# Two of eight chunks by ordinary products, six by seven products, and part of the splitting moved from GpSimd to VectorE

## What was changed

Of each of the last six tiles' eight chunks the first two are made in the ordinary way, with whole rows of the tile, and six with seven products. The sums of weight blocks are made for six chunks and not eight. In the last batch (`u >= Y_FIRST`) ScalarE copies one of a unit's two PSUM accumulators to SBUF, VectorE adds the other to give the float32 `y_raw`, ScalarE rounds that, and VectorE takes the rest; GpSimd no longer adds `y_hi` and `y_lo`. The rests of the last batch's first rows (`rest_first`) and of the token sums (`rest_t`) go from GpSimd to VectorE. The tiles' two halves are both 252 tokens wide in the middle tile, overlapping by two. The load schedule of the last batch is that of the other batches, `t_hi` and `t_lo` have one buffer and not two, and `part2` has a PSUM bank of its own except in the last tile.

```diff
-GROUP_AT = (1, 3, 5, 7)
+PLAIN = 2
+SEVENS = CHUNKS - PLAIN
+GROUP_AT = (3, 7, 11)
+Y_FIRST = 2 * 8 * (FIRST // 3)
+Y_RING = 4 * 2 * NA
...
+def seven(n):
+    return n % CHUNKS >= PLAIN
...
+def y_unit(f, m):
+    u = i_unit(f, m - 1)
+    return u if u is not None and u >= Y_FIRST else None
...
         def second_ps(n):
-            return h_ps[:, (n + 1) % 2, :]
+            return work_ps[:, 2, :] if double(n)[0] < TILES - 1 else h_ps[:, (n + 1) % 2, :]
...
+            def whole_row(n, r):
...
+                (chain_free if r else fifth_free)(n)
+                ps = (chain_ps if r else fifth_ps)(n)[:, 0:size]
+                for h in range(DH):
+                    hi, lo = (t[:, w, h, r * P:(r + 1) * P] for t in (win_hi, win_lo))
+                    yh, yl = y_hi[:, h, at:at + size], y_lo[:, h, at:at + size]
+                    mm = product(ps, [(hi, yh), (hi, yl), (lo, yh)], first=h == 0, last=h == DH - 1)
+                mm.then_inc(whole_mm, 1)
...
             for n in range(DOUBLES):
                 f, w = double(n)
+                if not seven(n):
+                    whole_row(n, 1)
+                    if n >= 1 and seven(n - 1):
+                        part3(n - 1)
+                    before(n, 0)
+                    before(n, 1)
+                    back_at(f, 2 * w)
+                    whole_row(n, 0)
+                    behind(n, 0)
+                    behind(n, 1)
+                    back_at(f, 2 * w + 1)
+                    continue
...
             def split_y(u):
                 act.wait_ge(back_mm, i_at(u) + 1)
+                if u >= Y_FIRST:
+                    act.wait_ge(y_whole, u - Y_FIRST)
+                    act.activation(y_apart, i_views(u)[1], ACT.Copy).then_inc(y_moved, 1)
+                    return
...
+            def round_y(u):
+                act.wait_ge(y_whole, u - Y_FIRST + 1)
+                y_wait(act, u)
+                act.activation(y_place(y_hi, u), y_raw_place(u), ACT.Copy).then_inc(y_hi_done, 1)
...
             def keep_part(n, k):
-                half = half_of(double(n)[0]) if k in (1, 2) else LEFT
+                if not seven(n):
+                    return
...
+            def add_y(u):
+                dve.wait_ge(y_moved, u - Y_FIRST + 1)
...
+                dve.tensor_tensor(y_raw_place(u), i_views(u)[0], y_apart, ALU.add).then_inc(y_whole, 1)
...
             def sum_top(n, b):
...
+                if not seven(n):
+                    return
...
             def sum_under(n):
-                half = half_of(double(n)[0])
+                if not seven(n):
+                    return
...
+            def rest_t(f):
+                half = halves_of(f)[3]
+                dve.wait_ge(t_hi_done, f - FIRST + 1)
+                rest(t_lo[:, :, 0:half], t_raw[:, :, 0:half], t_hi[:, :, 0:half]).then_inc(t_lo_done, 1)
+
+            def back_work(f, m):
+                y_work(f, m)
+                v = i_bpair(f, m - 2)
+                if v is not None:
+                    rest_first(v)
+                if f >= FIRST and m == 3:
+                    rest_t(f)
...
         def _(pool):
...
-            def rest_first(v):
-
-                pool.wait_ge(back_lo_done, v + 1)
-                rest(back_hi[ROWS:P, v % 2, :], back_raw[ROWS:P, :], back_hi[ROWS:P, v % 2, :]).then_inc(back_part_done, 1)
-                pool.wait_ge(back_part_done, v - HEAD_V + 1)
...
             def make_t(f):
...
-                pool.tensor_tensor(y_raw[:, :, 0:size], y_hi[:, :, at:at + size].bitcast(F32),
-                                   y_lo[:, :, at:at + size].bitcast(F32), ALU.add).then_inc(y_whole, 1)
-                pool.wait_ge(y_whole, k + 1)
-                b11, b12, b21, b22 = (y_raw[:, h, b * LEFT:b * LEFT + half] for h in range(DH) for b in range(2))
+                b11, b12, b21, b22 = (y_part_of(f, h, b) for h in range(DH) for b in range(2))
...
-            def rest_t(f):
-                half, k = half_of(f), f - FIRST
-                pool.wait_ge(t_hi_done, k + 1)
-                if k >= 2:
-                    pool.wait_ge(part_mm, 6 * CHUNKS * (k - 1))
-                rest(t_lo[:, f % 2, :, 0:half], t_raw[:, :, 0:half], t_hi[:, f % 2, :, 0:half]).then_inc(t_lo_done, 1)
-                pool.wait_ge(t_lo_done, k + 1)
...
+                    if f >= FIRST and m == 0:
+                        make_t(f)
```

More of the change, by code:

```diff
@@ L77, with halves_of, sevens, plains @@
 DOUBLES = (TILES - FIRST) * CHUNKS
-GROUP_AT = (1, 3, 5, 7)
[L81 to L108, removed]
+PLAIN = 2
[3 more added lines that the diff above has]
+Y_RING = 4 * 2 * NA
 LEFT = 250
-def half_of(f):
-    return TILE_AT[f % 3][1] - LEFT
+def halves_of(f):
+    at, size = TILE_AT[f % 3]
+    skip = 2 if f % 3 == 1 else 0
+    return at - skip, at + LEFT, skip, size - LEFT
 def double(n):
     return FIRST + n // CHUNKS, n % CHUNKS
-def part_at(n, name):
[L126 to L136, removed]
+def seven(n):
+    return n % CHUNKS >= PLAIN
+def sevens(n):
+    return n // CHUNKS * SEVENS + max(0, n % CHUNKS - PLAIN)
+def plains(n):
+    return n // CHUNKS * PLAIN + min(PLAIN, n % CHUNKS)
+def part_at(n, name):
+    return 6 * sevens(n) + "165724".index(name) + 1
 def s_unit(f, m):
@@ L346, in mixer_kernel @@
             sem(n) for n in ("w_loaded", "s_made", "s_step", "s_hi_done", "s_lo_done"))
-        y_whole, t_made, t_hi_done, t_lo_done = (sem(n) for n in ("y_whole", "t_made", "t_hi_done", "t_lo_done"))
+        y_moved, y_whole, t_made, t_hi_done, t_lo_done = (
+            sem(n) for n in ("y_moved", "y_whole", "t_made", "t_hi_done", "t_lo_done"))
         dft_loaded, idft_loaded, mixw_loaded, bias_loaded, slope_loaded = (
@@ L460, in y_wait, with y_raw_place, y_part_of @@
             if tiles > FIRST:
-                eng.wait_ge(part_mm, 6 * CHUNKS * (tiles - FIRST))
-                eng.wait_ge(three_mm, CHUNKS * (tiles - FIRST))
+                eng.wait_ge(part_mm, 6 * SEVENS * (tiles - FIRST))
+                eng.wait_ge(three_mm, SEVENS * (tiles - FIRST))
             elif tiles > 0:
                 eng.wait_ge(h_mm, STEPS * tiles)
+        def y_raw_place(u):
+            at = u // 2 % 4 * 2 * NA
+            return y_raw[:, u % 2, at:at + 2 * NA].rearrange("p (b a) -> p b a", b=2)
+        y_apart = y_more[:, :].rearrange("p (b a) -> p b a", b=2)
+        def y_part_of(f, h, b):
+            at, half = halves_of(f)[b] % Y_RING, halves_of(f)[3]
+            return y_raw[:, h, at:at + half]
         def chain_ps(n):
@@ L687, in _ @@
                         load_back(v)
-                    if f == FIRST - 1 and m + 1 in GROUP_AT:
-                        load_w(GROUP_AT.index(m + 1))
+                    if f == FIRST - 1 and m + 2 in GROUP_AT:
+                        load_w(GROUP_AT.index(m + 2))
                     if f == 0 and m == 0:
@@ L814, in inverse1 @@
                     pe.wait_ge(lo_zero, 1)
[L815 removed]
+                if u > Y_FIRST:
+                    pe.wait_ge(y_whole, u - Y_FIRST)
+                elif u >= I_HEAD:
                     pe.wait_ge(y_lo_done, u)
@@ L899, in part @@
                 f, w = double(n)
-                at, half = TILE_AT[f % 3][0], half_of(f)
+                first, second, _, half = halves_of(f)
                 s = {"5": 0, "6": 1, "7": 2, "3": 3}.get(name)
@@ L905, in part @@
                 else:
-                    hi, lo = (t[:, w, s, :] for t in (s_hi, s_lo))
+                    hi, lo = (t[:, w - PLAIN, s, :] for t in (s_hi, s_lo))
                 t = {"5": 0, "6": 1, "7": 2, "4": 3}.get(name)
                 if t is None:
-                    h, b = {"1": (0, 0), "2": (1, 0), "3": (1, 1)}[name]
-                    yh, yl = (y[:, h, at + b * LEFT:at + b * LEFT + half] for y in (y_hi, y_lo))
+                    h, at = {"1": (0, first), "2": (1, first), "3": (1, second)}[name]
+                    yh, yl = (y[:, h, at:at + half] for y in (y_hi, y_lo))
                 else:
-                    yh, yl = (y[:, f % 2, t, 0:half] for y in (t_hi, t_lo))
+                    yh, yl = (y[:, t, 0:half] for y in (t_hi, t_lo))
                 place = (chain_ps(n) if name in "1674" else second_ps(n) if name == "2" else fifth_ps(n))[:, 0:half]
@@ L916, in part, with chain_free @@
                 mm.then_inc(three_mm if name == "3" else part_mm, 1)
[L918 to L921, removed]
+            def chain_free(n):
                 if n == 0:
                     pe.wait_ge(g_done, FIRST * STEPS - 1)
-                else:
-                    pe.wait_ge(c11_done, n)
+                elif n == 1:
+                    pe.wait_ge(g_done, FIRST * STEPS)
+                elif seven(n - 2):
+                    pe.wait_ge(kept_done, 4 * sevens(n - 2) + 4)
+                else:
+                    pe.wait_ge(bent_row[1], n - 1)
+                if seven(n - 1) and double(n - 1)[0] == TILES - 1:
+                    pe.wait_ge(c11_done, sevens(n))
@@ new lines, in fifth_free @@
+            def fifth_free(n):
```

(170 more changed lines are left out.)

101 lines of the change are left out of this document (32 added, 69 removed).

## The computation

```python
X = np.fft.rfft(x, axis=1)
Yr = Xr @ w_r - Xi @ w_i + b_r
Yi = Xr @ w_i + Xi @ w_r + b_i
# soft threshold of Yr, Yi by 0.01
y = np.fft.irfft(Y, n=3008, axis=1)            # (4, 3008, 256)
h = y.reshape(12032, 256) @ w_in               # (12032, 2048)
g = np.maximum(h, 0) + alpha * np.minimum(h, 0)
out = g @ w_out                                # (12032, 256)
```

## Baseline

| what | before |
|---|---|
| median of the runs | 1394.93 us (lowest 1394.68) |
| the profiled execution's own time | 1396.5 us |
| its span in the trace | 1394.7 us |
| PE / DVE / ACT / POOL busy | 1362.1 / 1104.7 / 849.1 / 406.3 us |
| PE busy from 400 to 1030 us | 630.0 of 630 us |
| PE busy from 1030 to 1100 us | 64.80 of 70 us |
| PE busy from 1100 to 1200 us | 92.40 of 100 us |
| PE busy from 1300 to 1350 us | 48.95 of 50 us |
| PE waits from 970 us on, for `g_lo` of DVE | 8.9 us in 14 waits |
| the same, for `kept` of ACT | 7.2 us in 13 waits |

### Its profile

How to read it: one execution, slowest core, us unless ns; L and a number is a source line. 1 busy time by engine, 2 the same in 40 slices (tenths; PEclk the granted TensorE clock), 3 DMA queues, 4 the chain that set the end, 5 groups by cost and what they waited for, 6 DMA issues and landing times.

```text
span 1394.7 us, 23821 instructions
## 1 busy us (share of the span) xinstructions
PE 1362.1 (98%) x7462; PEld 1171.9 (84%) x7462; DVE 1104.7 (79%) x2026; ACT 849.1 (61%) x1917; POOL 406.3 (29%) x457
## 2 busy tenths in 40 slices
PE   9999999999999999999999999999999899998998
PEld 5998888888888888888888888888887777887888
DVE  7878689898766678888866768989867788887876
ACT  4876556666444566665544555755645666676675
POOL 3535423332003322332201422323314323213100
PEclk9999999999999999999999999999999999999999
DMA  8745523232123432232211532323213201101000
GB/s 268 208 141 179 148 60 80 64 91 64 43 47 85 125 90 83 63 93 70 54 44 37 150 92 60 86 69 80 69 42 95 54 19 38 39 12 39 15 16 16
DMA packets 173264, 109.05 MB, mean 78 GB/s; under 512 B 109359, under 2 KB 147931, under 8 KB 173139
## 3 DMA queue, kind: packets, MB, share of 16 engines
q1 hardware_dynamic: 170457, 103.78, 27.8%
q10 hardware_dynamic: 2409, 3.62, 0.7%
q0 software_dynamic: 272, 0.13, 0.0%
HBM read 69.98 MB, written 37.49 MB: 77 GB/s over the span
## 4 chain that ended last, share of the span: by engine, by line
PE 88%; DVE 5%; ACT 3%; issue 2%; DMA 1%; SPq 0%; POOL 0%; DVEq 0%; ACTq 0%; POOLq 0%
PE out_ps L710 37%; PE h_ps L710 33%; PE work_ps L710 13%; DVE g_lo L1482 2%; PE work_ps L823 2%; PE work_ps L755 2%; DVE g_raw L1694 1%; PE work_ps L825 1%; PE work_ps L756 1%; ACT g_hi L1312 1%; ACT under L1281 1%; DMA inv_sb<-inv_scratch 0%; DVE x_hi L1490 0%; DVE turned L1648 0%; DVE x_lo L1482 0%
## 5 line engine op out<-in xcount | busy, mean ns | idle before, releaser
L1256 ACT ACTIVATE rows<-h_ps 128x502 f32<-128x502 f32 (+1 forms) x288 | 168.7, 586 | 356.2 <-PE h_ps L710 356.1
L1586 DVE SCALAR_TENSOR_TENSOR g_raw<-rows,keep,h_ps 128x502 f32<-128x502 f32 (+1 forms) x288 | 210.2, 732 | 162.9 <-ACT rows L1256 160.7
L1482 DVE TENSOR_TENSOR g_lo<-g_raw,g_hi 128x502 fp32r<-128x502 f32 (+1 forms) x384 | 289.4, 754 | 19.2 <-ACT g_hi L1312 18.0
L710 PE MATMUL out_ps<-g_hi,wout_hi 128*128 128x502 f32 (+1 forms) x736 | 294.3, 400 | 9.2 <-DVE g_lo L1482 8.6
L710 PE MATMUL out_ps<-g_hi,wout_lo 128*128 128x502 f32 (+1 forms) x736 | 287.6, 391 | 0.0
L710 PE MATMUL out_ps<-g_lo,wout_hi 128*128 128x502 f32 (+1 forms) x736 | 286.9, 390 | 0.0
L710 PE MATMUL h_ps<-y_hi,win_hi 128*128 128x502 f32 (+3 forms) x672 | 252.8, 376 | 1.5 <-DVE top L1665 1.1
L710 PE MATMUL h_ps<-y_lo,win_hi 128*128 128x502 f32 (+3 forms) x672 | 251.7, 375 | 0.0
L710 PE MATMUL h_ps<-y_hi,win_lo 128*128 128x502 f32 (+3 forms) x672 | 251.1, 374 | 0.0
L1265 ACT ACTIVATE g_hi<-g_raw 128x502 fp32r<-128x502 f32 (+1 forms) x288 | 177.8, 617 | 5.3 <-DVE g_raw L1586 5.0
L710 PEld LDWEIGHTS out_ps<-g_hi,wout_lo 128*128 128x128 f32 x736 | 139.3, 189 | 28.7
(11 more groups left out here) (243 smaller groups left out, 2892.2 us busy)
## 6 DMA issues: line engine op xcount, KB each, us to landing
pair_raw<-fwd_scratch SPq DMA_DIRECT2D x96, 128.0 KB, 2.3
rows<-inv_scratch SPq DMA_DIRECT2D x61, 192.0 KB, 2.5
table<-in_twiddles_dram SPq DMA_DIRECT2D x28, 384.0 KB, 3.5
inv_scratch<-inv_sb SPq DMA_DIRECT2D x36, 256.0 KB, 2.2
x_raw<-in_x_dram SPq DMA_DIRECT2D x56, 160.0 KB
fwd_scratch<-staging SPq DMA_DIRECT2D x46, 192.0 KB, 2.2
inv_sb<-inv_scratch SPq DMA_DIRECT2D x122, 64.0 KB, 2.4
out_dram<-turned SPq DMA_DIRECT2D x120, 40.0 KB, 1.8
```

Source lines behind the costliest of these rows:

```text
L710: mm = pe.matmul(ps, lhs, rhs, start=(first and n == 0), stop=(last and n == len(terms) - 1), **kw)
L1256: act.activation(negpart[:, q % 2, 0:size], h_ps[:, q % 2, 0:size], ACT.Relu, scale=-1.0).then_inc(negpart_done, 1)
L1482: return dve.tensor_tensor(dst, whole, hi.bitcast(F32), ALU.subtract)
L1586: dve.scalar_tensor_tensor(g_raw[:, q % 2, 0:size], negpart[:, q % 2, 0:size], keep[:, m:m + 1], h_ps[:, q % 2, 0:size], ALU.mult, ALU.add ...
```

## Measured

Run time went down by 1.5%.

The kernel takes 1373.59 us after the change (1373.53 to 1373.67), against 1395.0 us before in the same runs: a ratio of 0.9847, 95% interval 0.9828 to 0.9867. The profiled execution took 1373.67 us, its span in the trace is 1371.8 us, 22.9 us shorter. One of the four executions of the kernel before (1986.0 us) and one of the nine of the kernel with two ordinary chunks alone (6491.2 us) ran far longer than all others and stand outside the ratios.

A forecast was written before the change was run, and what follows sets the result against it. The prediction took TensorE as the bound, with gaps only in the last six tiles: 1394.9 us less 14 us of gaps plus 3.3 us of added products, near 1385 us, range 1378 to 1394.

The forecast's parts named there:

- The size of the gaps: From 1030 to 1350 us PE lacks 23 us in four stretches; 12 to 16 us of it were expected to go.
- The cause: From 1030 to 1350 us, VectorE is slowed or kept from its operands while GpSimd runs, delaying TensorE; 23 us of gaps.
- The cost of the ordinary chunks: In 12 chunks, four whole-tile products take 2.72 us against 2.45 for seven products: 0.27 us more each, 3.3 us in all.
- All gaps put down to GpSimd's work: TensorE has no gaps outside the last six tiles; the 23 us from 1030 to 1350 us come with GpSimd's work.
- The way to the other side: In chunks carrying a unit, fuller ScalarE and VectorE work stalls TensorE as often as before: gaps stay 23 us, total 1398 us.

The follow-up runs named there:

- two ordinary chunks alone: Kernel before, with each late tile's first two chunks made by whole rows, part2's own bank and halves of 252, GpSimd's work left: 1389.4 us, ratio 0.9966.
- the moves alone: Kernel before, with rests of rows, token sums and last-batch y off GpSimd, part2's own bank, halves of 252; seven products throughout, old schedule: 1382.14 us, ratio 0.9912.
- both, old schedule: Kernel after the change, but with the last batch's loads, units, token sums, weight-sum steps and two token buffers as before: 1380.29 us, ratio 0.9888.

## Review

### Why the prediction was wrong: right cause, too small a gap

The prediction said 1385 us, 1378 to 1394, from 14 us of removed gaps less 3.3 us of added products. Measured: 1373.6 us, twice the forecast gain. The main cause of the gain, VectorE held up by GpSimd's work, was forecast and is shown: with some 45 us of this work moved off GpSimd, all chunks still made by seven products and the old load schedule, the kernel took 1382.1 us against 1394.7 before, 12.6 of the 21 us. The size of the gaps and one of their sources were not forecast.

**The cause: VectorE was held up while GpSimd read SBUF. Right, and shown.** With 43 us of additions on GpSimd that nobody reads, put into the kernel after the change, the time rose from 1373.6 to 1400.9 us, and a 0.7 us rest of VectorE lasted 2.69 us beside a 2.81 us addition. With memsets in their place, which only write SBUF, it was 1371.6 us, so it is not GpSimd's running as such, as the prediction put it, but its reading. The kernel with the moves alone (1382.1 us, seven products in every chunk) also has a PSUM bank of its own for one block product (`part2`) and both halves of the middle tile 252 tokens wide; these two were not tried by themselves, but a kernel with them, two ordinary chunks a tile and GpSimd's work left in place still waited 6.9 us for `g_lo`, against 1.5 us with the moves.

**The cost of the ordinary chunks, 0.27 us each and 3.3 us in all. In line with the trace.** In the kernel after, the three matmuls of a whole-tile product start 0.69 us before the next three (0.68 was taken). The sums in the table of this section close with 3.3 us.

**The size of the gaps, 23 us, of which 14 were to go. This is the step that failed: counted from start to start the gaps were 40.5 us, and 26.5 went.** The 23 us was read as what TensorE's busy column lacks. That column takes a matmul as busy until its modelled end, which lies behind the start of the next one, so a stall is counted short by that much, and a short one not at all. TensorE after the change, at a stall that has no idle time in the trace, and the busy column there:

```profile
1111.02 0.28 PE L696 MATMUL work_ps<-y_lo,s_hi 128*128 128x252 f32 x1
1111.13 0.28 PE L696 MATMUL work_ps<-y_hi,s_lo 128*128 128x252 f32 x1
1111.41 0.49 PE L696 MATMUL out_ps<-g_hi,wout_hi 128*128 128x502 f32 x1
1111.74 0.39 PE L696 MATMUL out_ps<-g_lo,wout_hi 128*128 128x502 f32 x1
1111.97 0.39 PE L696 MATMUL out_ps<-g_hi,wout_lo 128*128 128x502 f32 x1
```

```profile
1110.00:1120.00 10.00, 10.00 (x66) 8.83 (x65) 8.08 (x17) 7.93 (x19) 0.74 (x1) 1.00 0.19 49
```

A matmul of 252 columns is followed after 0.12 us and one of 502 after 0.23. Here the starts are 0.28 and then 0.33 us apart: 0.26 us are lost, and the column shows 10.00 of 10 us for this stretch. The other hidden loss is the clock. Before the change, after two stalls of 0.68 and 0.88 us:

```profile
1210.00:1220.00 10.00, 8.44 (x43) 7.19 (x43) 7.63 (x9) 4.33 (x11) 8.12 (x7) 0.83 0.25 56
```

```profile
1215.16 0.49 PE L710 MATMUL out_ps<-g_hi,wout_hi 128*128 128x500 f32 x1 [0.88 <-DVE g_lo L1482]
1215.49 0.39 PE L710 MATMUL out_ps<-g_lo,wout_hi 128*128 128x500 f32 x1
...
1216.71 0.63 PE L710 MATMUL out_ps<-g_hi,wout_hi 128*128 128x500 f32 x1
1217.13 0.62 PE L710 MATMUL out_ps<-g_lo,wout_hi 128*128 128x500 f32 x1
```

The matmuls now start 0.42 us apart in place of 0.23: the granted clock is at its lower level (1.2 of 2.4 GHz) for some 3.4 us of these ten (0.83 on the mean), and every one of these slow matmuls counts as busy. That loses about 1.7 us, by an estimate from these rows. The stretch held 43 matmuls; from 1140 us, with no stall, it was 67. This happened twice before the change (0.83 and 0.85), and not between 1030 and 1350 us after it.

TensorE's loss counted from start to start is the sum of what the starts are apart beyond 0.23, 0.12 and 0.09 us (matmuls of some 500, some 250 and 188 columns), where that is more than 0.03 us. From 1030 to 1350 us, with the sum 1394.7 us less the loss removed, plus 3.3 us where there are ordinary chunks:

| kernel | TensorE's loss, us | sum, us | its span, us |
|---|---|---|---|
| before | 40.5 | 1394.7 | 1394.7 |
| two ordinary chunks alone | 30.4 | 1387.9 | 1387.4 |
| moves off GpSimd alone | 25.3 | 1379.5 | 1379.3 |
| both, old schedule | 20.9 | 1378.4 | 1378.3 |
| after the change | 14.0 | 1371.5 | 1371.8 |
| after, with spare additions on GpSimd | 41.3 | 1398.8 | 1398.1 |
| after, with spare memsets on GpSimd | 12.9 | 1370.4 | 1369.5 |

Other roundings of the three spacings shift all losses by a few us together; what the change removed stays between 26 and 27 us. The busy column shows 16.3 of these 26.5 us (22.9 us lacking before, 6.6 after), and the rest it hides. The share removed, 65%, is close to the 61% that the prediction took (14 of 23), so it is the 23 that was mis-sized. The ordinary chunks alone removed 10.1 us and the moves alone 15.2, together 19.6: they end in part the same stalls. The Trainium skill warns in "Perfetto Trace Analysis", section "Identifying the Most-Contended Engine", that matmul busy time is not a good measure of how close a kernel is to its limit, as matmuls are pipelined. The trace agrees, and here pipelined matmuls look longer than they cost (0.39 us shown, 0.23 us from start to start), which is what fills the column over a stall. By that warning the 23 us should not have been taken for the size.

**All gaps put down to GpSimd's work. Wrong for some 6 us.** The prediction left the new schedule of the last batch's loads out, and said that TensorE has no gaps outside the last six tiles; but 3.9 of the 5.2 us that the busy column lacks from 1030 to 1100 us before the change lie ahead of 1090 us, in ordinary tiles. With the moves and the ordinary chunks but the old schedule the kernel took 1380.3 us, by the ratios 5.7 us more than with the new one. From 1030 to 1100 us TensorE then still waited 4.6 us at the unit's matmuls: 2.6 us for the rests of the rows loaded for them, and 2.0 us for nothing that the profile names. It also waited 4.9 us for `kept` in the tiles by seven products. With the new schedule the first are gone and the second are 0.7 us, against 4.9 us of new waits for `y_lo`. Why the schedule ends the waits for `kept` was not tried.

**The way to the other side, a fuller chain through ScalarE and VectorE.** It did not come about. TensorE's waits for `kept` were 7.2 us before the change, 5.0 us with the moves alone, which fill that chain, and 0.7 us after. The new waits, for `y_lo` at the start of a tile, sum to 4.9 us in four; there GpSimd's token sums still run and `y_lo` takes 437 ns in the mean against 350 for the y sum beside it that reads PSUM. That the two belong together is read from the trace and was not tried.

### What to carry to other kernels

Before work goes to GpSimd "because it is idle", look at what VectorE does meanwhile: two-input operations with all operands in SBUF may stand for about as long as the GpSimd operation that reads SBUF lasts (2.69 us beside 2.81 here), and if TensorE waits for them, a good part of GpSimd's microseconds is paid (27 us for 43 here). Tried here were to let VectorE do the work and to leave GpSimd what only writes. That a VectorE operation with one operand in PSUM runs on undisturbed was seen in the trace (0.41 us), but no operation was changed to that end. And measure TensorE's loss from start to start of its matmuls and by the granted clock, not by its busy column.

### What the hardware showed that had not been expected

- A GpSimd addition of 2.8 us held a VectorE subtraction of 0.7 us for 2.7 us, while a VectorE operation with one operand in PSUM ran at 0.41 us inside such an addition, and 32.5 us of GpSimd memsets held nothing up.
- Two stalls of under 1 us each, 1.8 us apart, were followed by about 3.4 us at TensorE's lower clock level. So a late VectorE result cost more than its own wait, by an estimate from these rows some 1.7 us more.
- GpSimd takes 1.3 us for 32 partitions by 512 and 2.66 us for 128 by 1004, so it is the columns that count in these two, and not the partitions; VectorE does the first in 0.70 us.
